# Attention and two mixture layers in one kernel: value tiles in whole rows with a shared block of ones, first-batch quarter sums on GpSimd, second dense weights prepared earlier

## The edit

The value windows `vw` keep a token's 512 values as one row, five windows one behind the other, and one last block of 64 ones serves all of them: a head's value matmul takes its own 64 columns and the block of ones (128 columns where it took 65), and `normalise` reads its layout. The raw values for pooling are loaded as whole tokens, four in a row (8 KB in a piece), in two loads where there were four. The first chunk of dense weights is loaded after the third window, and prepared from step 4 on instead of 2; the second from step 10 on instead of 13. The first batch's quarter sums and low parts go from VectorE to GpSimd, and two of ScalarE's high parts one and two steps later.

```diff
         kt = put("kt", [P, B, PAIRS, S])
-        vw = put("vw", [KE, NT, PAIRS, 2 * V1])
+        vw = put("vw", [KE, NT * H + 1, D])
         vd = put("vd", [KE, QC, PAIRS, 2 * V1])
...
-        v4 = put("v4", [SDC, 2 * B, QC, POOL, DM // 2], F32, first)
+        v4 = put("v4", [SDC, B, QC, POOL, DM], F32, first)
         assert at[0] <= first + 2 * KD * N * 4
...
         Q_SCALE_STEPS = [LOCALS + DOWNS, LOCALS + DOWNS + 1]
-        W_STEPS = [2, LOCALS + 3]
+        W_STEPS = [4, LOCALS]
         ROUTE_STEP = BATCH + X_LAG + 4
...
         def _(sp):
-            def load_v4(c):
-                b, hh = divmod(c, 2)
-                heads = slice(hh * DM // 2, (hh + 1) * DM // 2)
+            def load_v4(b):
                 for kc in range(QC):
                     rows = slice(kc * S // QC, (kc + 1) * S // QC)
-                    sp.dma_start(v4[:, c, kc], v[b, rows, heads].rearrange("(p r) n -> p r n", r=POOL)
-                                 ).then_inc(v4_load[c], 16)
+                    sp.dma_start(v4[:, b, kc].rearrange("p r n -> p (r n)"),
+                                 v[b, rows, :].rearrange("(p r) n -> p (r n)", r=POOL)).then_inc(v4_load[b], 16)
...
                     sp.wait_ge(vw_set, 1 if t == 0 else 2)
-                sp.dma_start(heads_of(vw[0:KW, t]), v[b, w0:w0 + KW, :].rearrange(
-                    "s (p d) -> s p d", p=PAIRS)).then_inc(v_load[t], 16)
+                sp.dma_start(vw[0:KW, t * H:(t + 1) * H, :].rearrange("s h d -> s (h d)"),
+                             v[b, w0:w0 + KW, :]).then_inc(v_load[t], 16)
             load_queries(0, 0)
-            load_chunk(0, CH, w_up[0])
             load_window(0, 0)
...
             load_window(0, 2)
-            load_v4(0)
+            load_chunk(0, CH, w_up[0])
             load_window(0, 3)
             load_window(0, 4)
-            load_v4(1)
+            load_v4(0)
             for hh in range(2):
...
                 load_keys(1, hh)
-                load_v4(2 + hh)
+            load_v4(1)
             load_chunk(1, CH, w_up[1])
...
                 b, hh = divmod(c, 2)
-                pool.wait_ge(v4_load[c], 16 * QC)
+                at = slice(hh * DM // 2, (hh + 1) * DM // 2)
+                pool.wait_ge(v4_load[b], 16 * QC)
                 for kc in range(QC):
-                    nc.gpsimd.tensor_tensor(v4[:, c, kc, 0:2], v4[:, c, kc, 0:2], v4[:, c, kc, 2:4],
+                    nc.gpsimd.tensor_tensor(v4[:, b, kc, 0:2, at], v4[:, b, kc, 0:2, at], v4[:, b, kc, 2:4, at],
                                             ALU.add).then_inc(v_sum, 1)
...
                     nc.gpsimd.tensor_tensor(heads_of(vd[0:SDC, kc, 2 * hh:2 * hh + 2]),
-                                            v4[:, c, kc, 0, :].rearrange("p (g d) -> p g d", g=2),
-                                            v4[:, c, kc, 1, :].rearrange("p (g d) -> p g d", g=2),
+                                            v4[:, b, kc, 0, at].rearrange("p (g d) -> p g d", g=2),
+                                            v4[:, b, kc, 1, at].rearrange("p (g d) -> p g d", g=2),
                                             ALU.add).then_inc(v_sum, 1)
...
             sum_values(3)
+
+            def quarter(k, half):
+                return xf[:, 2 * k:2 * k + 2, half * MC:half * MC + MC]
+
+            def sum_quarters(number):
+                a11, a21, a12, a22 = quarter(0, 0), quarter(0, 1), quarter(1, 0), quarter(1, 1)
+                q3, q1, q2, q4 = r_sums(0)
+                if number > 1:
+                    pool.wait_ge(s_step, number - 1)
+                if number == 3:
+                    pool.wait_ge(q_ready, A11)
+                if number == 4:
+                    pool.wait_ge(q_ready, A12)
+                dst, a, b, op = [(q3, a11, a21, ALU.subtract), (q1, a21, a22, ALU.add),
+                                 (q2, q1, a11, ALU.subtract), (q4, a12, q2, ALU.subtract)][number - 1]
+                nc.gpsimd.tensor_tensor(dst, a, b, op).then_inc(s_step, 1)
+
+            def lo(dst, src, hi):
+                return nc.gpsimd.tensor_tensor(dst, src, hi.bitcast(F32), ALU.subtract)
+
+            def plain_lo(which, k, half):
+                at = (slice(None), slice(2 * k, 2 * k + 2), slice(half * MC, half * MC + MC))
+                pool.wait_ge(q_hi_ready, which)
+                lo(x_lo[at], quarter(k, half), x_hi[at]).then_inc(q_ready, 1)
+
+            def sum_lo(which, number):
+                pool.wait_ge(q_hi_ready, which)
+                src = r_sums(0)[number - 1]
+                if number == 2:
+                    at = (slice(None), slice(0, 2), slice(MC, 2 * MC))
+                    lo(x_lo[at], src, x_hi[at]).then_inc(q_ready, 1)
+                else:
+                    i = {1: 1, 3: 0, 4: 2}[number]
+                    at = (slice(None), i, slice(None), slice(0, MC))
+                    lo(s_lo[at], src, s_hi[at]).then_inc(q_ready, 1)
+
+            pool.wait_ge(down_added, DOWNS)
+            sum_quarters(1)
+            sum_quarters(2)
+            plain_lo(A11, 0, 0)
+            plain_lo(A12, 1, 0)
+            sum_quarters(3)
+            sum_lo(Q3, 1)
+            sum_quarters(4)
+            sum_lo(Q1, 2)
+            sum_lo(Q2, 3)
+            sum_lo(Q4, 4)
+            plain_lo(A22, 1, 1)
...
                     sum_hi(0, 2)
-                if s == Q_STEP + 3:
+                if s == Q_STEP + 4:
                     sum_hi(0, 3)
-                if s == Q_STEP + 4:
+                if s == Q_STEP + 6:
                     sum_hi(0, 4)
...
                 n, _ = shape(u)
-                o = ps[0:n, bank(u) + O_BANK, 0:HALF * V1].rearrange("p (g d) -> p g d", g=2)
-                r = rs[0:n, u % 2, :].rearrange("p (g j) -> p g j", g=2)
-
-                nc.vector.reciprocal(r, with_sums(o)).then_inc(r_ready, 1)
+                xo_u, r_u = xo[0:n, u % 2, :], rs[0:n, u % 2, :]
+                if UNITS[u][1] == "local":
+                    o = ps[0:n, bank(u) + O_BANK, :].rearrange("p (h d) -> p h d", h=HALF)
+                    total, result, r = o[:, :, D:D + 1], o[:, :, 0:D], r_u.unsqueeze(2)
+                    dst, factor = xo_u.rearrange("p (h d) -> p h d", h=HALF), r.to_broadcast([n, HALF, D])
+                else:
+                    o = ps[0:n, bank(u) + O_BANK, 0:HALF * V1].rearrange("p (g d) -> p g d", g=2)
+                    total, result = with_sums(o), heads_of(o).rearrange("p g (j d) -> p g j d", j=2)
+                    r = r_u.rearrange("p (g j) -> p g j", g=2)
+                    dst = xo_u.rearrange("p (g j d) -> p g j d", g=2, j=2)
+                    factor = r.unsqueeze(3).to_broadcast([n, 2, 2, D])
+
+                nc.vector.reciprocal(r, total).then_inc(r_ready, 1)
                 dve.wait_ge(r_ready, u + 1)
...
                     dve.wait_ge(xt_ready, u - 1)
-                nc.vector.tensor_tensor(xo[0:n, u % 2, :].rearrange("p (g j d) -> p g j d", g=2, j=2),
-                                        heads_of(o).rearrange("p g (j d) -> p g j d", j=2),
-                                        r.unsqueeze(3).to_broadcast([n, 2, 2, D]), ALU.mult).then_inc(xo_ready, 1)
+                nc.vector.tensor_tensor(dst, result, factor, ALU.mult).then_inc(xo_ready, 1)
...
             nc.vector.memset(ones[:], 1.0).then_inc(ones_ready, 1)
-            nc.vector.memset(vw[96:KE, 0], 0.0).then_inc(vw_set, 1)
-            nc.vector.memset(vw[96:KE, 1:NT], 0.0).then_inc(vw_set, 1)
-            dve.wait_ge(vw_set, 2)
-            nc.vector.memset(with_sums(vw[96:KE].rearrange("s t p d -> s (t p) d")), EPS).then_inc(vw_set, 1)
+            nc.vector.memset(vw[96:KE, 0:H], 0.0).then_inc(vw_set, 1)
+            nc.vector.memset(vw[96:KE, H:NT * H], 0.0).then_inc(vw_set, 1)
+            nc.vector.memset(vw[96:KE, NT * H], EPS).then_inc(vw_set, 1)
             dve.wait_ge(vw_set, 3)
-            nc.vector.memset(with_sums(vw[0:KW].rearrange("s t p d -> s (t p) d")), 1.0).then_inc(vw_set, 1)
+            nc.vector.memset(vw[0:KW, NT * H], 1.0).then_inc(vw_set, 1)
             nc.vector.memset(pt[:], 1.0).then_inc(pt_set, 1)
...
                     lo(route[:, 0:KD, 1], route_raw[:], route[:, 0:KD, 0]).then_inc(route_lo_ready, 1)
-                if s == Q_STEP:
-                    dve.wait_ge(down_added, DOWNS)
-                    sum_quarters(0, 1)
-                    sum_quarters(0, 2)
-                if s == Q_STEP + 1:
-                    plain_lo(0, A11, 0, 0)
-                    plain_lo(0, A12, 1, 0)
-                if s == Q_STEP + 2:
-                    sum_quarters(0, 3)
-                    sum_lo(0, Q3, 1)
-                if s == Q_STEP + 3:
-                    sum_quarters(0, 4)
-                    sum_lo(0, Q1, 2)
-                if s == Q_STEP + 4:
-                    sum_lo(0, Q2, 3)
-                if s == Q_STEP + 5:
-                    sum_lo(0, Q4, 4)
-                    plain_lo(0, A22, 1, 1)
                 if s == T1_STEP + 1:
```

(12 more changed lines are left out.)

## The program it belongs to

```python
def _attn_ref(q, k, v):                      # B, H, S, D = 2, 8, 576, 64
    q_d, k_d, v_d = (a.reshape(B, H, Sd, 4, D).mean(axis=3) for a in (q, k, v))
    out_up = np.repeat(sm_attn(q_d, k_d, v_d), 4, axis=2)   # softmax attention over 144 pooled rows
    scores = np.where(abs(pos[:, None] - pos[None, :]) < 4, scale * q @ k.T, -1e9)
    return out_up + softmax(scores) @ v                     # plus attention to the 7 nearest keys

def _moe_ref(x, w_gate, w_val, w_out):       # 1152 x 512, 512 x 1536 twice, 1536 x 512
    g = x @ w_gate
    return (g * sigmoid(g)) * (x @ w_val) @ w_out

def _moe2_ref(x, w_gate, w1, w2):            # 8 experts, 512 x 1024 and 1024 x 512
    P = exp(x @ w_gate - max), then 8 rounds of row and column normalising
    return sum(P[:, e:e+1] * (relu(x @ w1[e]) @ w2[e]) for e in range(8))

def reference(...):
    return _moe2_ref(_moe_ref(x from _attn_ref, tokens x heads))
```

## Where the time went without the edit

| | before |
|---|---|
| median of 3 executions | 1073.96 us (1073.1 to 1074.76) |
| profiled execution, its own time | 1073.55 us |
| its span | 1071.8 us |
| TensorE busy | 1054.8 us (98%) |
| VectorE busy | 617.2 us (58%) |
| ScalarE busy | 429.5 us (40%) |
| GpSimd busy | 28.4 us (3%) |
| DMA packets | 23463, 58.77 MB; under 512 B 2124, under 2 KB 9468 |
| chain that ended last | PE 93%, DVE 4%, ACT 1%, issue 1%, DMA 1% |

### Profiler output for the unedited kernel

One profiled execution on the slowest core, in us unless ns is written; L12 is line 12 of the kernel. 1 busy time (PEld: TensorE's weight loads), 2 busy tenths in 40 slices (PEclk: granted clock), 3 DMA queues, 4 the chain that ended last, 5 costly groups with the idle time before them and its releaser, 6 DMA issues.

```text
span 1071.8 us, 17876 instructions
## 1 busy us (share of the span) xinstructions
PE 1054.8 (98%) x6855; PEld 965.5 (90%) x6855; DVE 617.2 (58%) x1055; ACT 429.5 (40%) x783; POOL 28.4 (3%) x43
## 2 busy tenths in 40 slices
PE   8998999999999999999999999999999999999998
PEld 5787999999999889988998998899899889989987
DVE  6887787864676575553644555364455536445532
ACT  4785454443664323431532343153234315323421
POOL 7200000000000000000000000000000000000000
PEclk9999999999999999999999999999999999999999
DMA  9600011122222101300210130021013002101011
GB/s 274 188 21 2 21 60 40 44 76 66 93 61 99 40 20 33 106 20 1 81 56 20 39 98 20 0 81 56 20 39 98 20 0 87 50 20 39 20 39 49
DMA packets 23463, 58.77 MB, mean 55 GB/s; under 512 B 2124, under 2 KB 9468, under 8 KB 23420
## 3 DMA queue, kind: packets, MB, share of 16 engines
q1 hardware_dynamic: 23276, 57.59, 17.2%
q10 hardware_dynamic: 144, 0.59, 0.1%
HBM read 55.81 MB, written 2.36 MB: 54 GB/s over the span
## 4 chain that ended last, share of the span: by engine, by line
PE 93%; DVE 4%; ACT 1%; issue 1%; DMA 1%; SPq 0%; ACTq 0%; DVEq 0%
PE ps L1548 45%; PE ps L1428 44%; PE ps L1500 1%; ACT e_t L516 1%; PE ps L1454 1%; DMA qt<-qT 1%; PE ps L1471 1%; PE ps L1505 0%; DVE nm L888 0%; PE ps L1466 0%; DVE w_lo L881 0%; PE ps L1515 0%; PE ps L1478 0%; DVE x_lo L881 0%; PE ps L1666 0%
## 5 line engine op out<-in xcount | busy, mean ns | idle before, releaser
L1428 PE MATMUL ps<-w_hi,h_hi 128*128 128x512 f32 x576 | 224.9, 390 | 0.5 <-DVE h_lo L1290 0.5
L1428 PE MATMUL ps<-w_lo,h_hi 128*128 128x512 f32 x576 | 224.2, 389 | 0.0
L1428 PE MATMUL ps<-w_hi,h_lo 128*128 128x512 f32 x576 | 224.2, 389 | 0.0
L1548 PE MATMUL ps<-x_hi,w_hi 128*128 128x288 f32 x688 | 204.1, 297 | 0.7 <-DVE h L1326 0.4
L1548 PE MATMUL ps<-x_lo,w_hi 128*128 128x288 f32 x688 | 203.6, 296 | 0.0
L1548 PE MATMUL ps<-x_hi,w_lo 128*128 128x288 f32 x688 | 202.5, 294 | 0.0
L782 ACT ACTIVATE h_hi<-h 128x1024 fp32r<-128x1024 f32 (+1 forms) x80 | 77.2, 974 | 240.0 <-PE ps L1428 217.1
L1302 DVE SCALAR_TENSOR_TENSOR acc<-ps,prob_e,acc 128x512 f32<-128x512 f32 x63 | 47.2, 750 | 191.2 <-PE ps L1428 191.2
L1548 PE MATMUL ps<-s_hi,w_hi 128*128 128x288 f32 x516 | 153.1, 297 | 3.9 <-ACT u L681 2.2
L1548 PE MATMUL ps<-s_hi,w_lo 128*128 128x288 f32 x516 | 152.7, 296 | 0.0
L1548 PE MATMUL ps<-s_lo,w_hi 128*128 128x288 f32 x516 | 152.6, 296 | 0.0
(11 more groups left out here) (185 smaller groups left out, 1368.2 us busy)
## 6 DMA issues: line engine op xcount, KB each, us to landing
raw<-w SPq DMA_DIRECT2D x64, 512.0 KB, 3.5
raw<-w_up SPq DMA_DIRECT2D x12, 512.0 KB, 4.1
raw<-w_out SPq DMA_DIRECT2D x16, 384.0 KB, 3.1
vw<-v SPq DMA_DIRECT2D x10, 252.0 KB
qt<-qT SPq DMA_DIRECT2D x4, 576.0 KB, 8.0
v<-v SPq DMA_DIRECT2D x8, 288.0 KB
out<-acc SPq DMA_DIRECT2D x9, 256.0 KB, 2.0
kt<-kT SPq DMA_DIRECT2D x3, 576.0 KB, 9.3
```

The source lines that it names most:

```text
L1428: done = nc.tensor.matmul(dst, a, b, start=first and n == 0, stop=last and n == len(terms) - 1)
L1548: done = nc.tensor.matmul(ps[:, bank + sub, 0:MC], a, b, start=fresh and n == 0, stop=n == len(terms) - 1, skip_group_check=True)
```

## Forecast, written ahead of the run

The kernel was taken as bound by TensorE at 98%, the change acting on the first 90 us. The terms -1.7 -0.5 -0.5 -2 +0.5 gave about -4.2 us; forecast 1069.6 us, range 1066.0 to 1073.2.

## Measured

New time over old: 1.0028, so close to no change.

| | before | after |
|---|---|---|
| median | 1073.96 us (17 runs, 1071.21 to 1077.28) | 1076.94 us (17 runs, 1073.46 to 1080.69) |
| ratio, 95% interval | | 1.0028 (1.0017 to 1.0040) |
| span of the profiled run | 1071.8 us | 1075.8 us |
| VectorE busy | 617.2 us | 612.0 us |
| GpSimd busy | 28.4 us | 44.0 us |

A forecast was written before the change was run, and what follows sets the result against it.

The forecast's parts named there:

- the second dense weights' earlier step: Steps 12 to 16 become 9 to 13: 1.6 us of sums cost about 1 us more, freeing later units as much: 0.
- The quarters off VectorE: Eleven operations of about 0.7 us leave VectorE; the chain shortens only around 76 us, by about 2 us.
- the forecast 1.2: GpSimd needs some 1.2 us per quarter operation, 13 us in all from about 60 us, well before 90 us.
- 1.7 us for the queries: At the start, the dense chunk moved behind the second half of the queries gives the chain 1.7 us.
- 0.5 for the sums: VectorE's weight sums at 12.44 to 16.15 us go two steps later; most come back, 0.5 us net gain.
- 0.5 for the clock: TensorE stands less beforehand, so part of the low clock (0.70) at 20 to 25 us may go: 0.5 us gain.
- The 128-column value matmuls: 128 columns instead of 65 should cost little: 0.5 us more over the stretch bound by TensorE.
- the strongest rival: 128-column matmuls take 0.4 us more in each of 20 units; with crowded step 9, 1077 us; chance of slower 0.09.
- the crowded step 9: At step 9 the second weights' 1.6 us of sums meet the query pooling, costing about 1 us more.

## Review

### Why the prediction was wrong

It forecast 1069.6 us, in a range of 1066.0 to 1073.2: 4.4 us faster than the kernel before, where its five terms add up to 4.2. Measured were 1076.94 us beside 1073.96, slower by 0.28% (0.17% to 0.40%).

**The main cause is the second dense weights' earlier step.** The prediction said: the sums meet the query pooling of step 9, where they cost about 1 us more, and free the later units about as much, so 0. That is the step that failed: measured, it cost 3 to 4 us. The kernel before with this step alone moved from 13 to 10 took 1078.45 us (six runs) beside 1074.53, 3.9 us more; the changed kernel with it moved back took 1073.93, 3.0 us less, and its ratio to the kernel before went from 1.0028 (1.0017 to 1.0040) to 0.9988 (0.9976 to 1.0001). Two maxima are held up: that of unit 10 behind 3.2 us of pooling and sums, and that of unit 14 behind low parts that meet GpSimd's value sums and take 1.49 us instead of 0.42. TensorE then stands still, in the traces with this step and no fillers there, for 1.9 to 4.7 us at unit 10 and for 1.4 us at unit 14. With the step moved from 13 to 12 only, the second meeting alone was left and cost 2.0 us (1076.03 beside 1073.99).

**What of the step failed: not the balance of VectorE's time, but what the stands do to the clock.** In the changed kernel the maximum of unit 14 comes 3.73 us later than with the second weights at step 13 again, but that of unit 15 only 1.54 us and that of unit 27 1.78 us, and of these a low clock at 56 to 60 us makes 1.7. Most of the hold-up was made up, nearly as forecast. The prediction priced the clock at 0.5 us, as a gain at the start, and set nothing against the stands at units 10 and 14. With the clock counted out (from each run's time go 1074 us times the share by which its granted clock is below full; worked out, not measured) the step costs 0.8 us of 3.7 between the means in the kernel before, and 0.2 of 2.9 in the changed one. The mean clock fell from 0.9950 to 0.9923 in the first case; it rose from 0.9947 to 0.9972 when the step was undone in the second. The traces go the same way: between 40 and 66 us a low clock of 0.50 costs 1.7 to 5.1 us in all eight with an earlier step and no added fillers there, and nothing in the two with such fillers. It doesn't follow each stand: in the changed kernel's trace it stands behind unit 14 alone, in that of the step alone behind unit 10 alone.

In time, the clock's part was shown at one other stand of the changed kernel, at the dense layer's start: eight fillers in it, with nothing else changed, took the clock from 0.9947 to 0.9977 and the ratio from 1.0028 to 1.0005 (0.9993 to 1.0016). Filling the two stands of units 10 and 14, in the kernel before with the early step, went the same way (1.0048 to 1.0029) and is within its uncertainty. So how much of the time the clock costs behind these two stays argued.

**Without this step the forecast would have failed too.** The changed kernel without it has a ratio of 0.9988 (0.9976 to 1.0001), at most 2.6 us faster, where the other terms came to 4.2. The terms that didn't come are the next two.

**The quarters off VectorE (forecast 2 us less).** Alone they changed nothing: 1.0010 (0.9995 to 1.0025). The chain did show a maximum held up by two low parts at 76 us, but the next maximum followed 1.55 us behind it, so that the two steps took 4.80 us, and 5.15 without the low parts: the hold-up was made up at once, in a stretch where TensorE is the last at nearly every other place. GpSimd took 1.41 us for each, the forecast 1.2 was low, and it was done by 84.4 us, in time as said.

**The start (forecast 1.7 us for the queries, 0.5 for the sums, 0.5 for the clock).** The second half of the queries was there before VectorE asked for it at 10 us, and the maximum of unit 2 came 4.15 us earlier, that of unit 5 5.2 us. So the terms were too small there, and yet not worth it: the lead was 1.95 us at unit 8 and lost at unit 10. Even with the second weights at step 13 only 0.55 us of it are left at unit 10. The first weights' sums no longer stand at 12 to 16 us, but their low parts stand at 23 to 32 us, beside the scaling and pooling of queries and GpSimd's value sums, where operations of 0.3 to 0.4 us took 1.3 to 1.5. Measured, the first chunk's move was worth 0.9 us (1077.83 without it, 1076.94 with it) and, with the second weights late, 1.4 us (1075.28 and 1073.93), both within their uncertainty. The low clock of 20 to 25 us went too, and came back at 34 to 40 us behind a stand of 2.16 us.

**The 128-column value matmuls (forecast 0.5 us more; the strongest rival named 0.4 us in each of 20 units and the crowded step 9, and ended at 1077 us).** Eight of them take 0.88 us instead of 0.79. Alone they cost no time: 0.9996 (0.9985 to 1.0007). With the clock counted out they cost 1.4 us alone and 2.8 in the changed kernel, and at least as much comes back in clock (0.9974 where the kernel before beside it had 0.9957; 0.9947 where 65 columns had 0.9904). The rival's crowded step was right, its matmuls were not; that its 1077 us is the measured time is luck. The raw values in 8-KB pieces were no loss either: with 1-KB pieces again the changed kernel took 1078.18 us.

### What to carry to other kernels

Work put between the operations of a chain that alternates between engines has to be placed by what its engine and its neighbour do at that very step: three steps earlier, the same operations stood behind a pooling and met GpSimd's sums, and cost 3.9 us. A chain of waits shows where an operation is in the way, not what its removal is worth: here maxima held up by 0.7 and 3.7 us were mostly made up at the next unit. That is read from the pace of the stretch without it. What was not made up was the granted clock behind a stand. So where TensorE stands for 1.4 us or more in front of a dense stretch, look at the clock behind the stand: eight filler matmuls there, together with wider value matmuls, gave 0.14% (0.05% to 0.23%) and calm times.

### What the runs showed of the hardware

- The low clock followed stands of TensorE from 1.4 us on: 0.50 and 0.67 at 56 to 60 us behind one of 1.45 us, 0.50 to 0.86 at 34 to 40 us behind one of 2.16 us. It did not follow each: in the changed kernel's trace, from which both are, the clock stayed at 0.98 or more behind a stand of 2.12 us, and with the second weights late, the one of 2.17 us at the dense layer's start was followed by a clock of 1.00. What decides that, these runs don't tell. The Trainium skill's page "TensorE: Matmul & The Clock Gate" (Part 1) says that the clock depends on how busy TensorE has been and has two levels; the traces agree, with 0.50 and 1.00 in stretches of 2 us.
- Narrower matmuls for TensorE went with a lower clock and a slower kernel: with the second weights at step 13, 65-column value matmuls had a clock of 0.9922 and 1076.12 us (1.0009 to 1.0032 of the kernel before), 128 columns 0.9972 and 1073.93 (0.9976 to 1.0001). With the early step it was 0.9904 and 1078.78 us against 0.9947 and 1076.94, there within the uncertainty of the times. The edit also changes how the values are loaded, so that TensorE's lesser work is the reason is argued.
- VectorE and GpSimd hold each other up: a low part of 0.42 us took 1.49 beside GpSimd's sums in the changed kernel, in both versions of the kernel before with earlier weights and with the raw values in 1-KB pieces again, and the pair of sums beside it took 2.85 us instead of 2.50. The reductions and products that read the matmul results (0.67 and 0.42 us) kept their times beside GpSimd. The Trainium skill's page "SBUF — State Buffer" (two separate sides) calls the port pair that the two share an exclusive lock, held for the whole instruction; the traces agree, with 1.07 us added at a time, less than one of GpSimd's sums of about 1.3 us.
